# Attention and two gated layers on one core: one block, and the weights of the gated layers prepared inside the attention layer's last steps

## The diff under test

One block takes the place of two. The functions `attention_memory` and `gated_memory` give out the addresses: the gated layers' tiles now lie on those of attention, and the ones written early lie where attention's are free by then. `attention` only keeps its arguments; `attention_part` and `gated_part` hold the old bodies, and all engines go from one to the other without a common stop. Moved into attention's steps are:

- w_in of the first layer: loaded at step 22, and split in three parts at the ends of steps 23, 24 and 25 (ScalarE, then VectorE).
- w_sg: loaded at step 26 (before: 25) once w_in's parts are done; six transposes into p3 in each of steps 28 to 33, ScalarE's copy after s_sb's, VectorE's difference ahead of ar_sb.
- x of batch 0, tokens 0 to 639: loaded by SyncE at step 32, and split after ScalarE's copy of vp_t and after VectorE's y_t. Tokens 640 to 767 are loaded after the last write of y for batch 0, and split at the head of `gated_part`; the v products of the sixth tile of tokens wait for them.
- g_ln and conv_w at steps 32 and 33; the bias load after the last write.

The first w_out, the second w_in and the second w_out are loaded at the head of `gated_part` into buffers of their own, and split during batch 0: by ScalarE after u's first and second gelu, by VectorE between v's normalisation and the first gate. The row of edge zeros shrinks from a fill of 1540 columns to two of 2 columns, and the identity matrix is not made a second time.

```diff
@@ attention, SyncE @@
-                if s == NU + 1:
-                    sp.wait_ge(scanned, 2 * NU)
-                    sp.dma_start(staged, to_stage).then_inc(stage_in, 16)
-            sp.wait_ge(y_out, 16 * 4 * (NC // 2))
-            sp.wait_ge(stage_in, 16)
+                if s == NC - 2:
...
+                        sp.dma_start(gm.raw_b[0:kn, n, :], w1_dram[n * P:n * P + kn, :]).then_inc(gm.raw_in[0], 16)
+                if s == W1_STEP + NK:
+                    sp.wait_ge(gm.w_lo, NK)
...
+                    sp.dma_start(gm.raw_a, to_stage).then_inc(gm.raw_in[1], 16)
+                if s == NC + LAG - 1:
...
+                    load_x(slice(0, gm.xa))
+                    sp.wait_ge(r_full, NU)
+                    load_last(slice(0, gm.xa))
...
+            sp.dma_start(gm.bias[:], b_sg.rearrange("(o s) -> o s", o=1).to_broadcast([P, S])).then_inc(gm.small_in, 16)
+            sp.wait_ge(y_out, 16 * 4 * (NC // 2 - 1))
+            sp.wait_ge(gm.x0_out, 16)
+            load_x(slice(gm.xa, S))
+            load_last(slice(gm.xa, S))
@@ attention, ScalarE @@
+                n = wsg_tile(s)
+                if n is not None:
+                    act.wait_ge(gm.wsg_full, n + 1)
...
+                    act.activation(as_two(gm.wsg[0][n]), p3[:, :, 0:S // 2], ACT.Copy).then_inc(gm.wsg_hi, 1)
...
+                if 0 <= s - W1_STEP < NK:
+                    hi, _, src = W1_PARTS[s - W1_STEP]
...
+                    act.activation(hi, src, ACT.Copy).then_inc(gm.w_hi, 1)
+                if s == NC + LAG - 1:
+                    for m in range(NK):
...
+                        act.activation(gm.xs[0][m][:, 0:gm.xa], gm.x_first[m][:, 0:gm.xa], ACT.Copy).then_inc(gm.x_hi, 1)
+                    act.wait_ge(t_out, T_OUT[SETS])
+                    act.activation(gm.xs[1][NF][HK:P].rearrange("p (a n) -> p a n", n=P), free(ident[HK:P], 0, [[0, TT], [1, P]]),
+                                   ACT.Copy, scale=0.0).then_inc(gm.x_hi, 1)
@@ attention, VectorE @@
+                n = wsg_tile(s)
+                if n is not None:
+                    dve.wait_ge(gm.wsg_hi, n + 1)
+                    dve.tensor_tensor(as_two(gm.wsg[1][n]), p3[:, :, 0:S // 2], as_two(gm.wsg[0][n]).bitcast(F32), ALU.subtract).then_inc(gm.wsg_lo, 1)
@@ attention, TensorE @@
+                n = wsg_tile(s)
+                if n is not None:
+                    pe.wait_ge(gm.raw_in[1], 16)
+                    pe.wait_ge(vt_out, s - LAG)
+                    for m in range(TT):
+                        last = pe.transpose(p3[:, m // 3, (m % 3) * P:(m % 3 + 1) * P], gm.raw_a[:, m, n * P:(n + 1) * P], ident[:])
+                    last.then_inc(gm.wsg_full, 1)
...
+                    if wsg_tile(s) is not None:
+                        pe.wait_ge(gm.wsg_lo, wsg_tile(s) + 1)
@@ gated layers, TensorE @@
-            pe.wait_ge(w_lo, N_SPLIT)
+                if b == 0:
+                    pe.wait_ge(w_lo, W1_DONE)
+                    pe.wait_ge(x_hi, NK + 1)
...
+                def wait_x_end(m):
+                    pe.wait_ge(x_lo, NK + m + 1)
@@ gated layers, ScalarE @@
+                    if b == 0 and f == 0:
+                        high(WO_PART, raw_in[2], 16)
+                    if b == 0 and f == 1:
+                        act.wait_ge(held["y_out"], held["y_count"])
+                        for part in W2_PARTS:
+                            high(part, raw_in[3], 16 * NK)
+                        high(WO2_PART, raw_in[4], 16)
@@ gated layers, VectorE @@
+                if b == 0:
+                    low_w(WO_PART, WO_DONE)
+                    for n, part in enumerate(W2_PARTS):
+                        low_w(part, WO_DONE + n + 1)
+                    low_w(WO2_PART, WO2_DONE)
+                    dve.wait_ge(small_in, 48)
```

More of the change, by code:

```diff
@@ L8, with attention_memory, sb, on_stage @@
 ACT = mybir.ActivationFunctionType
-def attention(nc, r, k, v, w, a, b, x_dram, m_dram, t_dram, staged, to_stage):
+class Tensors:
+    pass
+def attention_memory(nc, stage):
+    P, C, H, D, HP = 128, 32, 8, 40, 64
+    RE, RA, RN, RK, RR, RV = 12, 11, 10, 12, 2, 2
+    RAW = H * 2 * HP
+    t = Tensors()
+    with ExitStack() as ctx:
+        def sb(name, shape, dt=F32):
+            return ctx.enter_context(nc.sbuf_tensor(name, shape, dt))
+        def on_stage(off, dims):
+            whole = stage[:]
+            return bass.AP(whole.tensor, whole.offset + off, ap=[list(whole.ap[0])] + [list(d) for d in dims])
+        t.RINGS = RE, RA, RN, RK, RR, RV
+        t.raw = {n: [on_stage(RAW * i, [[2 * HP, H], [HP, 2], [1, HP]]), sb(f"raw_{n}", [P, H, 2, HP])[:]] for i, n in enumerate("wakb")}
+        t.w_one = on_stage(4 * RAW, [[1, 16 * C]])
+        t.one_heads = on_stage(4 * RAW, [[C, 16]])
+        t.w_fore = sb("w_fore", [P, 16, C])
+        t.w_back = sb("w_back", [P, 16, C])
+        t.e_scan = sb("e_scan", [P, 16, C])
+        t.r_scan = sb("r_scan", [P, 16, C])
+        t.kb_t = sb("kb_t", [P, 2, 4, P])
+        t.raw_r = sb("raw_r", [P, H, HP])
+        t.prod = sb("prod", [P, C * C // 4])
+        t.t_pair = sb("t_pair", [P, 2, C, C])
+        t.e_t = sb("e_t", [P, RE, 4, 2, 2, C])
+        t.a_t = sb("a_t", [P, RA, 4, 2, 2, C])
+        t.kb_n = sb("kb_n", [P, RK, 2, 4, 2, D])
+        t.n_t = sb("n_t", [P, RN, 8, 2, C])
+        t.r_t = sb("r_t", [P, RR, 2, 4, 2, 2, 2, C])
+        t.t_sb = sb("t_sb", [P, 2, 4, 2, 4, C])
+        t.vp = sb("vp", [P, RV, 2, H, HP])
+        t.x_sb = sb("x_sb", [P, H, D])
+        t.z = sb("z", [P, 2, H, HP])
+        t.s_sb = sb("s_sb", [P, 2, 8, 2, D])
+        t.vp_t = sb("vp_t", [P, 8, P])
+        t.ar_sb = sb("ar_sb", [P, 2, H, C])
+        t.y_t = sb("y_t", [P, H, 2, 2 * C])
+        t.mask = sb("mask", [P, C])
+        t.e_inv = sb("e_inv", [P, 16])
+        t.e_end = sb("e_end", [P, RE, 16])
+        t.ident = sb("ident", [P, P])
+    return t
@@ L31, in attention @@
     PAIRS = P
-    assert B == 4 and H == 8 and D <= HP and S % (4 * C) == 0
-    RE, RA, RN, RK, RR, RV = 12, 11, 10, 12, 2, 2
+    assert B == 4 and H == 8 and D == 40 and S % (4 * C) == 0
+    RE, RA, RN, RK, RR, RV = mem.RINGS
+    raw, w_one, raw_r, w_fore, w_back, e_scan, r_scan = mem.raw, mem.w_one, mem.raw_r, mem.w_fore, mem.w_back, mem.e_scan, mem.r_scan
+    e_inv, e_end, e_t, a_t, kb_t, kb_n, n_t, r_t = mem.e_inv, mem.e_end, mem.e_t, mem.a_t, mem.kb_t, mem.kb_n, mem.n_t, mem.r_t
+    t_pair, prod, t_sb, vp, x_sb, z, s_sb, vp_t = mem.t_pair, mem.prod, mem.t_sb, mem.vp, mem.x_sb, mem.z, mem.s_sb, mem.vp_t
@@ L44, in sem @@
+    if True:
         def sem(name):
[L45 to L80, removed]
+            return sems.enter_context(nc.semaphore(name))
@@ L1197, in _, with attention, gated_layers @@
                         pool.wait_ge(g_lo, (b + 1) * FT)
[L1198 removed]
+                    pool.tensor_tensor(result[m][0:kn], xs[0][m][0:kn].bitcast(F32), xs[1][m][0:kn].bitcast(F32),
                                        ALU.add).then_inc(r_sum, 1)
+GIVEN = Tensors()
+def attention(nc, r, k, v, w, a, b, x_dram, m_dram, t_dram, staged, to_stage):
+    GIVEN.inputs = r, k, v, w, a, b
+    GIVEN.scratch = m_dram, t_dram
+    GIVEN.to_stage = to_stage
+def gated_layers(nc, stage, x_dram, w_in, g_ln, b_sg, w_out, w2_in, conv_w, w2_out, out):
+    B, S, DM = x_dram.shape
+    with ExitStack() as sems:
+        psum = [sems.enter_context(nc.psum_tensor(f"p{n}", [128, 2, 512], F32)) for n in range(4)]
+        mem = attention_memory(nc, stage)
+        g = gated_memory(nc, stage, sems, B, S, DM, w_in.shape[1], conv_w.shape[0])
+        with nc.Block() as block:
+            held = attention_part(nc, block, sems, mem, g, psum, *GIVEN.inputs, x_dram, *GIVEN.scratch,
+                                  w_in, GIVEN.to_stage, g_ln, b_sg, conv_w)
+            gated_part(nc, block, sems, g, psum, held, stage, x_dram, w_in, w_out, w2_in, conv_w, w2_out, out)
 _INS = ['r', 'k', 'v', 'w', 'a', 'b', 'moe_w_in', 'moe_g_ln', 'moe_w_sg', 'moe_b_sg', 'moe_w_out',
```

330 lines of the change are left out of this document (195 added, 135 removed).

## The computation

```python
# attention: B=4, H=8, S=768, D=40; state is D x D per head
for t in range(S):
    y[:, :, t] = einsum('bhd,bhde->bhe', rt, state)
    Sa = einsum('bhde,bhe->bhd', state, at)
    state = state * wt[:, :, None, :] - einsum('bhd,bhe->bhde', Sa, bt) + einsum('bhd,bhe->bhde', vt, kt)
x = y.transpose(0, 2, 1, 3).reshape(B, S, 320)
# first gated layer: w_in 320 x 1024, w_sg 768 x 768, w_out 512 x 320
h = gelu_tanh(x @ w_in);  u, v = h[..., :512], h[..., 512:]
v_n = (v - mean(v)) / sqrt(var(v) + 1e-6) * g_ln
v_s = einsum('ts,bsd->btd', w_sg, v_n) + b_sg[None, :, None]
x = x + (u * v_s) @ w_out
# second gated layer: w_in 320 x 1024, conv_w 3 x 1024, w_out 1024 x 320
h = relu(x @ w_in);  c = conv over three tokens of h with conv_w
out = (h * sigmoid(c)) @ w_out
```

## Baseline

| what | value |
|---|---|
| median of 3 runs | 937.16 us (933.8 to 943.86) |
| the profiled execution | 935.59 us, of which the span is 933.9 us |
| TensorE busy | 804.7 us, 86% of the span |
| VectorE, ScalarE, GpSimd busy | 509.8, 384.9 and 303.0 us |
| mean granted clock of TensorE | 0.92 of full speed |

### Its profile

One profiled execution on the slowest core, in us unless ns is written; L12 is line 12 of the kernel. 1 busy time (PEld: TensorE's weight loads), 2 busy tenths in 40 slices (PEclk: granted clock), 3 DMA queues, 4 the chain that ended last, 5 costly groups with the idle time before them and its releaser, 6 DMA issues.

```text
span 933.9 us, 29876 instructions
## 1 busy us (share of the span) xinstructions
PE 804.7 (86%) x13477; PEld 744.9 (80%) x13477; DVE 509.8 (55%) x699; ACT 384.9 (41%) x512; POOL 303.0 (32%) x477
## 2 busy tenths in 40 slices
PE   3779879899898887878409998999899998999987
PEld 3668778788887776767409998999899998999987
DVE  3978555576576422222455348644686347753484
ACT  1212334434343342333445137641667216661264
POOL 4188887194592688300003020031001120030200
PEclk9968989989999887897759999999999998999999
DMA  9989478558744446241530010100001001010001
GB/s 117 120 108 138 83 124 129 82 96 121 128 81 89 89 108 158 37 88 32 173 107 1 1 35 1 60 1 1 34 1 60 1 0 34 18 43 1 1 0 43
DMA packets 235787, 59.37 MB, mean 64 GB/s; under 512 B 226288, under 2 KB 230924, under 8 KB 235660
## 3 DMA queue, kind: packets, MB, share of 16 engines
q1 hardware_dynamic: 173516, 47.94, 26.2%
q10 hardware_dynamic: 62144, 9.51, 7.9%
HBM read 43.01 MB, written 14.42 MB: 61 GB/s over the span
## 4 chain that ended last, share of the span: by engine, by line
PE 39%; DVE 5%; ACT 3%; DMA 2%; issue 1%; SPq 0%; DVEq 0%; ACTq 0%
PE pp L898 37%; DVE stage L1166 4%; PE pp L978 2%; ACT stage L1071 2%; DVE w L1086 1%; DVE big L1086 1%; ACT stage L1066 1%; DMA tmp<-in_moe_w_in_dram 1%; DMA rows_raw<-in_moe_conv_w_dram 1%; DMA tmp<-x_scratch 0%; ACT w L1016 0%; ACT tmp L1063 0%; DMA out_dram<-stage 0%; SPq L825 0%; ACT stage L1081 0%
## 5 line engine op out<-in xcount | busy, mean ns | idle before, releaser
L321 POOL TENSOR_TENSOR prod<-t_pair 128x30 f32<-128x30 f32 (+9 forms) x180 | 106.5, 592 | 81.1 <-DMA t_pair<-m_scratch 67.0
L898 PE MATMUL pp<-xs,w 128*128 128x384 f32 x640 | 117.3, 339 | 0.2
L898 PEld LDWEIGHTS pp<-xs,w 128*128 128x128 f32 x640 | 112.9, 189 | 1.8 <-ACT stage L1063 1.5
L324 POOL TENSOR_TENSOR t_pair<-t_pair,prod 128x30 f32<-128x30 f32 (+9 forms) x180 | 106.0, 589 | 14.1
L1184 POOL TENSOR_TENSOR big<-stage,big 128x1024 fp32r<-128x1024 f32 x12 | 28.8, 2404 | 250.2 <-DVE stage L1130 250.2
L898 PE MATMUL pp<-wo,big 128*128 128x320 f32 x576 | 94.5, 324 | 13.0 <-DVE big L1086 12.7
L898 PEld LDWEIGHTS pp<-wo,big 128*128 128x128 f32 x576 | 90.4, 198 | 16.0 <-issue 13.6
L898 PE MATMUL pp<-wsg,big 128*128 128x384 f32 x576 | 102.0, 338 | 0.0
L898 PEld LDWEIGHTS pp<-wsg,big 128*128 128x128 f32 x576 | 101.4, 188 | 0.0
L442 DVE TENSOR_TENSOR ar_sb<-p,mask 128x512 f32<-128x512 f32 x24 | 16.6, 692 | 106.4 <-PE p L588 106.4
L898 PE MATMUL pp<-w,xs 128*128 128x512 f32 x192 | 47.0, 405 | 26.8 <-DVE xs L1086 26.8
(11 more groups left out here) (131 smaller groups left out, 1506.1 us busy)
## 6 DMA issues: line engine op xcount, KB each, us to landing
raw_r<-in_r_dram SPq DMA_DIRECT2D x48, 80.0 KB, 3.5
vp<-in_v_dram ACTq DMA_DIRECT2D x96, 40.0 KB
x_scratch<-y_t SPq DMA_DIRECT2D x48, 80.0 KB
out_dram<-stage SPq DMA_DIRECT2D x12, 320.0 KB, 2.3
m_scratch<-n_t SPq DMA_DIRECT2D x48, 64.0 KB, 2.5
t_pair<-m_scratch SPq DMA_DIRECT2D x6, 512.0 KB, 4.9
t_scratch<-t_pair SPq DMA_DIRECT2D x6, 512.0 KB, 3.8
t_sb<-t_scratch SPq DMA_DIRECT2D x24, 128.0 KB, 4.0
```

The source lines that it names most:

```text
L321: pool.tensor_tensor(p_v, tp[:, 0:s, s:s + 1].to_broadcast([PAIRS, s, n]), tp[:, s:s + 1, s + 1:C].to_broadcast([PAIRS, s, n]), ALU.mult). ...
L324: pool.tensor_tensor(tp[:, 0:s, s + 1:C], tp[:, 0:s, s + 1:C], p_v, ALU.add).then_inc(elim, 1)
L898: last = pe.matmul(out_of(p, half), l, r, start=step == 0 and first, stop=step == steps - 1 and not part)
```

## Timing with the edit

Change in run time: -3.6%.

The changed kernel takes 904.9 us (median of 4 runs, 903.42 to 905.94) where the kernel before takes 938.01 (4 runs, 933.8 to 943.86). The ratio is 0.9642, with a 95% interval from 0.9587 to 0.9696: 3.6% faster. The profiled execution took 905.94, its span is 904.2. 908 was forecast, with a range from 898 to 921.

A forecast was written before the change was run, and what follows sets the result against it. It took TensorE (busy 86%) as the bound in attention's tail, and the idle stretch before the first v product as winnable: -34.1 + 6 = -28.1 us from 935.59 gives 907.5, stated as a median of 908, range 898 to 921.

The forecast's parts named there:

- The seam: Between attention's end and the gated layers: products with w_sg start at 478.0 where they started at 512.12, -34.1 us.
- One sign: Start of the gated layers: TensorE's first v product comes 2 to 4 us after its last attention product.
- The tail: Attention's steps 28 to 32: thirty added transposes are paid, 5 us; with copies +6 us, bounds 0 and 14.
- Rival 1: Attention's tail: gaps in which TensorE waits for nothing shown absorb the transposes, costing 1 us; 903 us, chance 0.13.
- the likeliest case: Whole kernel: the forecast itself, tail cost 3 to 10 us and x's end within 2 us; 903 to 914, chance 0.64.
- The weights in batch 0: Splits of three weights inside batch 0 are covered by products with w_sg: 0 us, up to 7.6 without cover.
- Rival 2: Batch 0: x's end or the weights come 5 us later, splits push gate and buffers; +7, 915 us, chance 0.09.
- Rival 3: Steps 28 to 32: added transposes and waits put TensorE at the low clock, middle 14 us; 922 us, chance 0.09.
- Rival 4: Dense products after attention: lost idle rest lowers the granted clock; at 0.90 +49.6 us, 957 us, chance 0.02.

The follow-up runs named there:

- order: Changed kernel with only ScalarE's and VectorE's order at attention's end altered, w_sg's last tile copied after one of x's three pieces: median 909.6 us.
- gelu: Changed kernel with the split of x's last 128 tokens moved behind v's first gelu (VectorE's inside v's first statistics): median 903.2 us.
- again: The changed kernel run once more with no edit, as a control: median 905.2 us.
- early: Changed kernel with the copies and subtractions of batch 0's three weights moved to just behind x's end, ahead of v's first gelu: median 922.3 us.

## Looking back

### Why the prediction was right

**The seam.** -34.1 was worked out, -34.7 measured. The parts came out one by one: the last y_t 2.8 us later in relation to vp_t (2.6 measured), v and u in 24.2 us (479.5 - 455.3 = 24.2, up to the wait), x's end on ScalarE's list 14.0 us after the common point (462.45 - 449.3 = 13.2), and a wait of 2.6 us ahead of w_sg's products (2.47). "order" and "gelu" show that these two are the bounds, by taking each away. That the wait itself came out at 2.6 is in part luck: it is between 2.2 and 3.9 us in the seven profiles with this order, by TensorE's clock at the start of v, while the seam stays the same. One sign was wrong in the prediction's own terms: v was to start 2 to 4 us after attention's last product, where its sum has v at 451.1, right behind 451.0; the rows show no gap.

**The tail.** This is the term that was mis-sized. I took 5 us for thirty transposes in steps 28 to 32, and 0.5 us for w_sg's copies there. Measured are 0.2 for the whole stretch in the two profiles shown and some 0.9 over ten. My reason, that TensorE bounds the tail and so each addition is paid, was wrong: a step consists of TensorE's work at a clock that rose as work was added (0.89 to 0.97), and of gaps. Rival 1 had this outcome, but by the gaps alone; the clock was the larger part. The rest of what lies ahead of the seam is 0.9 us in steps 23 to 27, against the 0.5 taken for w_in's copies, and 3.3 ahead of step 22, which was not in the sum and lies within scatter. So the whole, -29.7 of the span against -28.1, came so near by luck, because scatter filled most of what the transposes did not cost. Without it the difference would be -33, which is 902.6 for the profiled execution, just below the likeliest case (903 to 914) and inside the range. The medians say the same: they differ by 33.1 us (938.0 to 904.9), and by 35.1 on the chip of "again" (940.3 to 905.2).

The rule of the page "TensorE: Matmul & The Clock Gate" (the Trainium skill, Part 4), that transposes do not count as TensorE's work for the clock, would have given 922. These runs disagree: in the five steps the granted clock was 0.89 without, 0.92 with five, 0.95 to 1.00 with thirty, 1.00 with sixty and 0.97 with 120 transposes. The kernel before had shown it already. Its 36 transposes of w_sg run alone, behind 5.33 us in which TensorE was idle; its windows over them (columns as above):

```profile
453.50:455.50 2.00, 1.95 (x9) 1.95 (x10) 0.00 (x0) 0.37 (x1) 0.00 (x0) 0.50 0.70 211
455.50:457.50 2.00, 2.00 (x12) 2.00 (x11) 1.20 (x2) 1.25 (x2) 0.00 (x0) 0.52 0.97 363
457.50:459.50 2.00, 2.00 (x19) 1.82 (x17) 1.73 (x3) 1.87 (x3) 0.00 (x0) 1.00 0.96 234
```

They begin at the low level, 1.2 GHz, and end at the high one, 2.4 GHz, with nothing but transposes on TensorE in between. The prediction says that no row shows what more transposes do to the clock; this stretch of the same trace could have told.

**The weights in batch 0.** 0 us, as said: VectorE was late for the first gate by 0.5 us (0.9 forecast), and "from there to the end" is 0.5 longer than before, within what the twelve others show (420.6 to 425.3 in all). "early" gives the price of the missing cover, 14.7.

**Not seen.** Rival 2 has no mark in the rows, since no wait stands ahead of the products with the first w_out, and the one of 3.1 us ahead of the second's is as long before. Rival 3 went the other way (the clock rose). Rival 4 neither: from the 18th slice on the clock reads 9 but for one 8.

### What to carry to other kernels

Work that one engine does alone between two phases can lie in the tail of the first, if its operands are there; count then what now stands ahead of the last output on each engine's list, since the next phase hangs on that output (here 2.6 us, of which 1.8 came back by another order). Put a late operand behind the first operation that does not need it, not ahead of it (3.1 us). Where TensorE's clock is not full, an addition to its list may cost little, and only a run tells: here 1 us for 4 us of transposes.

### What was not expected of the hardware

TensorE's busy time hardly grew with thirty more transposes (49.0 to 50.0 us over five steps), because the granted clock went from 0.89 to 0.97.

VectorE's subtraction of 1280 columns took 2.62 us while GpSimd worked beside it (479.55 to 481.91), and 1.49 in "early", where GpSimd was idle:

```profile
480.64 2.62 DVE L1222 TENSOR_TENSOR wo<-raw_wo,wo 128x1280 fp32r<-128x1280 f32 x1 [1.17 <-ACT wo L1145]
```

```profile
479.55 2.36 POOL L1318 TENSOR_TENSOR big<-stage,big 128x1024 fp32r<-128x1024 f32 x1 [2.49 <-DVE stage L1258]
```

```profile
464.14 1.49 DVE L1220 TENSOR_TENSOR wo<-raw_wo,wo 128x1280 fp32r<-128x1280 f32 x1 [3.64 <-ACT wo L1145]
```

By the Trainium skill, page "SBUF — State Buffer", section "SBUF: two separate sides", a VectorE instruction with two inputs in SBUF and a GpSimd instruction that reads SBUF share a pair of ports, which the one that starts first holds for its whole length. The rows agree in the main: GpSimd started first, its last 1.27 us fall into the subtraction, and 1.27 + 1.49 is 2.76, near the 2.62. In all twelve profiles in which GpSimd's instruction runs 1.26 to 1.32 us into it, the subtraction takes 2.60 to 2.67. It cost nothing here, since the first gate waited for TensorE anyway.
